# Attention scores and values on quarters of the TensorE array, in a kernel of linear attention and two expert layers

**Profile.** How to read it: one execution, slowest core, us unless ns; L and a number is a source line. 1 busy time by engine, 2 the same in 40 slices (tenths; PEclk the granted TensorE clock), 3 DMA queues, 4 the chain that set the end, 5 groups by cost and what they waited for, 6 DMA issues and landing times.

```text
span 883.0 us, 13379 instructions
## 1 busy us (share of the span) xinstructions
PE 876.8 (99%) x5280; PEld 736.2 (83%) x5280; DVE 401.1 (45%) x706; ACT 286.5 (32%) x579; POOL 4.6 (1%) x17
## 2 busy tenths in 40 slices
PE   8999999999999999999999999999999999999998
PEld 7999988888888888888888888888888888888886
DVE  7987674445555444431242454243342343333232
ACT  4643232223223222322433433332322323322332
POOL 2000000000000000000000000000000000000000
PEclk9999999999999999999999999999999999999999
DMA  7866554233334421214411300200200200000000
GB/s 235 301 174 174 152 127 122 78 78 115 87 87 113 137 80 43 78 29 127 143 41 49 108 1 1 72 0 1 72 1 0 72 1 1 36 1 1 36 0 37
DMA packets 79310, 66.47 MB, mean 75 GB/s; under 512 B 46480, under 2 KB 65008, under 8 KB 79248
## 3 DMA queue, kind: packets, MB, share of 16 engines
q1 hardware_dynamic: 79120, 65.42, 24.9%
q0 software_dynamic: 128, 0.20, 0.1%
HBM read 46.20 MB, written 14.68 MB: 69 GB/s over the span
## 4 chain that ended last, share of the span: by engine, by line
PE 96%; DVE 1%; DMA 1%; SPq 1%; issue 1%; ACT 0%; DVEq 0%
PE acc_ps L491 44%; PE up_ps L474 14%; PE up_ps L473 14%; PE up_ps L475 14%; PE bank_a L401 3%; PE bank_t L435 1%; PE bank_t L428 1%; PE up_ps L435 1%; PE up_ps L451 1%; DMA stage<-w_in 1%; PE up_ps L508 0%; DMA att_in<-alpha 0%; DVE kk L675 0%; SPq L265 0%; SPq L250 0%
## 5 line engine op out<-in xcount | busy, mean ns | idle before, releaser
L491 PE MATMUL acc_ps<-g_hi,wout_hi 128*128 128x512 f32 (+1 forms) x624 | 235.2, 377 | 0.1
L473 PE MATMUL up_ps<-x_hi,win_hi 128*128 128x512 f32 (+1 forms) x624 | 232.7, 373 | 0.0
L491 PE MATMUL acc_ps<-g_hi,wout_lo 128*128 128x512 f32 (+1 forms) x624 | 232.7, 373 | 0.0
L491 PE MATMUL acc_ps<-g_lo,wout_hi 128*128 128x512 f32 (+1 forms) x624 | 232.6, 373 | 0.0
L474 PE MATMUL up_ps<-x_lo,win_hi 128*128 128x512 f32 (+1 forms) x624 | 232.6, 373 | 0.0
L475 PE MATMUL up_ps<-x_hi,win_lo 128*128 128x512 f32 (+1 forms) x624 | 232.5, 373 | 0.0
L745 DVE TENSOR_TENSOR h<-h 128x512 f32<-128x512 f32 x96 | 66.4, 692 | 243.4 <-ACT h L589 243.4
L751 DVE TENSOR_TENSOR g_lo<-h,g_hi 128x512 fp32r<-128x512 f32 (+1 forms) x208 | 133.3, 643 | 89.8 <-ACT g_hi L584 89.8
L582 ACT ACTIVATE h<-up_ps 128x512 f32<-128x512 f32 (+1 forms) x112 | 60.1, 537 | 271.3 <-PE up_ps L475 265.5
L589 ACT ACTIVATE h<-up_ps 128x512 f32<-128x512 f32 x96 | 57.4, 598 | 262.9 <-PE up_ps L475 262.9
L491 PEld LDWEIGHTS acc_ps<-g_hi,wout_hi 128*128 128x128 f32 x624 | 117.4, 188 | 21.9 <-DVE wout_lo L767 0.3
(11 more groups left out here) (96 smaller groups left out, 490.3 us busy)
## 6 DMA issues: line engine op xcount, KB each, us to landing
att_in<-alpha SPq DMA_DIRECT2D x24, 258.5 KB, 3.3
att_in<-k SPq DMA_DIRECT2D x24, 256.0 KB, 3.7
att_in<-q SPq DMA_DIRECT2D x24, 256.0 KB, 4.2
stage<-w_in SPq DMA_DIRECT2D x16, 384.0 KB, 5.3
stage<-w_out SPq DMA_DIRECT2D x16, 384.0 KB, 4.2
turned_dram<-y SPq DMA_DIRECT2D x20, 256.0 KB, 4.1
kk_tok<-turned_dram SPq DMA_DIRECT2D x80, 64.0 KB, 2.7
att_in<-v SPq DMA_DIRECT2D x24, 192.0 KB, 3.0
```

The costliest lines, as they stand in the source:

```text
L473: pe.matmul(bank, win_hi[:, c, w], x_hi[:, c, cols], start=(c == 0), stop=False)
L491: last = pe.matmul(acc_ps[c][:, wide], a, b, start=(m == 0 and i == 0), stop=(m == MT - 1 and i == 2))
```

**Starting point.**

- time, median of 3: 884.73 us
- the profiled execution: 884.75 us, span 883.0 us
- TensorE matmul (PE) busy: 876.8 us, 99%
- TensorE weight load (PEld) busy: 736.2 us, 83%
- VectorE (DVE) busy: 401.1 us, 45%
- ScalarE (ACT) busy: 286.5 us, 32%
- granted TensorE clock: full in all 40 slices
- chain that ended last: PE 96%
- of it scores L401 / decayed and values L428, L435: 3% / 1% for each bank named

**Task.**

```python
for t in range(S):
    state = alpha[:, :, t, :, None] * state + einsum('bhd,bhe->bhde', k[:, :, t], v[:, :, t])
    y[:, :, t] = einsum('bhd,bhde->bhe', q[:, :, t], state)
x = y.transpose(0, 2, 1, 3).reshape(B * S, H * D)
h = x @ moe_w_in;   x = (h * tanh(softplus(h))) @ moe_w_out
h = x @ moe2_w_in;  out = (maximum(h, 0) ** 2) @ moe2_w_out
```

**Modification.** A chunk's 128 positions are treated as two halves of 64. Scores are computed for one half of the keys at a time: 64 columns of weights, going to one half of a bank's partitions, against all 128 queries for the early keys and against the late 64 queries alone for the late keys. Values take 64 keys as rows at a time, in the same way. For odd pairs the halves are exchanged, so that two pairs occupy four quarters of the array; v is reordered on the host, and the turned keys (on VectorE) and the transposes follow it. Masks and scores are 192 columns for a group of two pairs instead of 2 x 128. In the loop the order becomes: decayed product, scores of group 0, values of the early keys, scores of group 1, values of the late keys, state update. TensorE waits for the decayed products to be done before the early values, and for the early values before the late ones. The causal mask is built in four steps by GpSimd, after the other constants.

```diff
-                for p in range(PAIRS):
-                    for row, bank in ((0, room.a), (HP, room.b)):
-                        last = pe.matmul(bank[:, p, :], room.kk[row:row + HD, p, :],
-                                         room.qq[row:row + HD, p, :], start=True, stop=True)
+                for late in range(2):
+                    for p in (2 * g, 2 * g + 1):
+                        keys, to = slice(late * HP, (late + 1) * HP), (late + p) % 2 * HP
+                        cols = slice(late * P, late * P + P - late * HP)
+                        for row, bank in ((0, room.a), (HP, room.b)):
+                            last = pe.matmul(bank[to:to + HP, g, cols], room.kk[row:row + HD, p, keys],
+                                             room.qq[row:row + HD, p, late * HP:P], start=True, stop=True)
...
-                pe.wait_ge(v_loaded[slot], loads(s) * Q)
-                for odd in range(2):
-                    for p in range(odd, PAIRS, 2):
-                        for half in range(2):
-                            col = (2 * p + half) * HD
-                            last = pe.matmul(place(p, half), v_in[:, slot, col:col + HD], score[:, half, p, :],
-                                             start=(fresh and p < 2), stop=(p >= 2), skip_group_check=True)
-                    last.then_inc(y_done[odd], 1)
+                    last.then_inc(decayed_done, 1)
+
+            def att_values(s, late):
+
+                room, slot, fresh = room_of(s), s % 2, s % CPB == 0
+                if late == 0:
+                    pe.wait_ge(scorea_ready, s + 1)
+                    pe.wait_ge(scoreb_ready, s + 1)
+                    pe.wait_ge(v_loaded[slot], loads(s) * Q)
+
+                    wait(pe, decayed_done, s - s // CPB)
+                else:
+
+                    pe.wait_ge(first_done, s + 1)
+                cols = slice(late * P, late * P + P - late * HP)
+                for p in range(PAIRS):
+                    row = (late + p) % 2 * HP
+                    for half in range(2):
+                        col = (2 * p + half) * HD
+                        last = pe.matmul(place(room, p, half, late * HP), v_in[row:row + HP, slot, col:col + HD],
+                                         score[row:row + HP, half, p // 2, cols],
+                                         start=(fresh and late == 0 and p < 2), stop=(late == 1 and p >= 2),
+                                         skip_group_check=True)
+                    if late == 1 and p >= 2:
+                        last.then_inc(y_done[p % 2], 1)
+                if late == 0:
+                    last.then_inc(first_done, 1)
...
             for s in range(EARLY):
-                att_scores(s)
+                for g in range(GROUPS):
+                    att_scores(s, g)
                 att_keys(s)
...
-                att_values(s)
+                att_decayed(s)
+                att_values(s, 0)
                 att_state(s)
+                att_values(s, 1)
...
                 up(it)
...
-                if (s := chunk_at(it, VALUES)) is not None:
-                    att_values(s, it)
+                new, s = chunk_at(it, SCORES), chunk_at(it, VALUES)
+                if new is not None and new < TURN:
+                    att_keys(new)
+                if s is not None:
+                    att_decayed(s, it)
+                if new is not None:
+                    att_scores(new, 0)
+                if s is not None:
+                    att_values(s, 0)
+                if new is not None:
+                    att_scores(new, 1)
+                if s is not None:
+                    att_values(s, 1)
                     att_state(s, it)
...
-                dve.transpose(y[:, s % 2, :], room_of(s).kk_flat).then_inc(kk_turned, 1)
+                to = y[:, s % 2, :].rearrange("p (a o t) -> p a o t", o=2, t=P)
+                keys = room_of(s).kk_flat.rearrange("p (a o h t) -> p a o h t", o=2, h=2, t=HP)
+                dve.transpose(to[:, :, 0, :], keys[:, :, 0, :, :]).then_inc(kk_turned, 1)
+                dve.transpose(to[:, :, 1, :], keys[:, :, 1, ::-1, :]).then_inc(kk_turned, 1)
...
-                keep = causal[:, :].rearrange("p (a t) -> p a t", a=1).to_broadcast([P, PAIRS, P])
+                if s == 0:
+                    dve.wait_ge(causal_set, 1)
+                keep = causal[:, :].rearrange("p (a t) -> p a t", a=1).to_broadcast([P, GROUPS, SW])
```

More of the change, by code:

```diff
@@ L20 @@
 HP = 64
+GROUPS = PAIRS // 2
+SW = P + HP
 W = PAIRS * P
@@ L100, in build @@
         kk_tok = sb("kk_tok", [P, PAIRS, P])
-        score = sb("score", [P, 2, PAIRS, P])
+        score = sb("score", [P, 2, GROUPS, SW])
         state, kept = sb("state", [P, PAIRS, HD]), sb("kept", [P, PAIRS, HD])
@@ L109, in build @@
         g_first, f_first = sb("g_first", [P, PAIRS, P]), sb("f_first", [P, PAIRS, P])
-        causal, ident = sb("causal", [P, P]), sb("ident", [P, P])
+        causal, ident = sb("causal", [P, SW]), sb("ident", [P, P])
         up_ps = [ps(f"up_ps{i}", [P, TILE]) for i in range(2)]
@@ L122, in __init__ @@
             def __init__(self, banks, values, inc, kk, qq):
-                self.a, self.b, self.t = (self.pairs(b[:, :]) for b in banks)
+                self.a, self.b = (b[:, 0:GROUPS * SW].rearrange("p (g t) -> p g t", g=GROUPS) for b in banks[:2])
+                self.t = self.pairs(banks[2][:, :])
                 self.y = [b[:, 0:W // 2].rearrange("p (a t) -> p a t", a=PAIRS // 2) for b in values]
@@ L175, in build @@
         half_moved = [sem(f"half_moved{i}") for i in range(2)]
-        const_set, blank_set, ones_set = sem("const_set"), sem("blank_set"), sem("ones_set")
+        const_set, blank_set, ones_set, causal_set = (
+            sem("const_set"), sem("blank_set"), sem("ones_set"), sem("causal_set"))
+        half_causal = sem("half_causal")
         up_done, down_done, acc_done, res_ready = sem("up_done"), sem("down_done"), sem("acc_done"), sem("res_ready")
@@ L190, in build @@
         kept_ready, inc_done, state_ready = sem("kept_ready"), sem("inc_done"), sem("state_ready")
+        decayed_done, first_done = sem("decayed_done"), sem("first_done")
         y_done, y_ready = ([sem(f"y_{x}{i}") for i in range(2)] for x in ("done", "ready"))
@@ L253, in load_values @@
                 wait(sp, inc_done, s - 1)
+                wait(sp, y_done[1], s - 1)
                 sp.dma_start(v_in[:, s % 2, :], v[s // CPB, s % CPB, :, :]).then_inc(v_loaded[s % 2], Q)
@@ L271, in store_keys @@
             def store_keys(s):
-                sp.wait_ge(kk_turned, s - TURN + 1)
+                sp.wait_ge(kk_turned, 2 * (s - TURN + 1))
                 wait(sp, kk_loaded, (s - 1 - TURN) * BLKS * Q)
@@ L385, in att_keys @@
                 wait(pe, state_ready, before(s))
-                for p in range(PAIRS):
-                    last = pe.transpose(room.t[:, p, :], room.kk[:, p, :], ident[:, :])
+                for p in range(0, PAIRS, 2):
+                    pe.transpose(room.t[:, p, :], room.kk[:, p, :], ident[:, :])
+                for p in range(1, PAIRS, 2):
+                    for row in (0, HP):
+                        last = pe.matmul(room.t[row:row + HP, p, :], room.kk[:, p, HP - row:P - row], ident[:, :],
+                                         start=True, stop=True)
@@ L388, in att_keys, with att_scores @@
                 last.then_inc(kkT_done, 1)
-            def att_scores(s):
+            def att_scores(s, g):
                 room = room_of(s)
[L392 to L396, removed]
-                    for odd in range(2):
-                        wait(pe, y_ready[odd], before(s))
-                for p in range(PAIRS):
-                    for row, bank in ((0, room.a), (HP, room.b)):
-                        last = pe.matmul(bank[:, p, :], room.kk[row:row + HD, p, :],
-                                         room.qq[row:row + HD, p, :], start=True, stop=True)
-                last.then_inc(score_done, 1)
@@ L405, in att_values @@
[L405 to L417, removed]
+                if g == 0:
+                    pe.wait_ge(qq_ready, s + 1)
+                    wait(pe, scorea_ready, before(s))
+                    wait(pe, scoreb_ready, before(s))
+                    if s <= EARLY:
+                        for odd in range(2):
+                            wait(pe, y_ready[odd], before(s))
@@ L420, in att_values, with place, att_decayed @@
+                if g == GROUPS - 1:
+                    last.then_inc(score_done, 1)
+            def place(room, p, half, first=0):
+                row = (half + p) % 2 * HP
+                return room.y[p % 2][row:row + HD, p // 2, first:P]
+            def att_decayed(s, it=None):
+                room = room_of(s)
+                if s < EARLY:
+                    pe.wait_ge(scorea_ready, s + 1)
+                    pe.wait_ge(scoreb_ready, s + 1)
+                else:
                     pe.wait_ge(kktok_ready, TURN)
@@ L423, in att_values @@
```

(57 more changed lines are left out.)

**Predicted.** TensorE's queue was taken as the bound; per block 0.35 us from columns plus two shape switches of 0.1, less 0.2 for waits, net 0.35 x 21 = 7.3, less 0.5: 878 us, 872 to 884 in 8 of 10 cases.

**Effect.** Faster: a run takes 0.94% less time than it did.

The changed kernel takes 876.18 us, the median of 4 runs (875.88 to 876.83), against 884.57 us for the kernel before (now 4 runs); the ratio is 0.9906, with a 95% interval of 0.9889 to 0.9923. It is faster by 8.4 us.

The account below looks back on a forecast made before the run.

Parts of the forecast that it names:

- TensorE sets the time, and an instruction of the block costs what it adds to its queue, in program order: Whole kernel: TensorE holds 96% of the chain of waits, so each attention instruction costs what it adds to its queue.
- 21 equal blocks: Attention blocks of the 21 chunks inside the expert layers: each lasts 3.05 us and saves a net 0.35 us.
- Narrow instructions cost nearly as much as wide ones, so 0.15 us is saved: Scores and values, per block: the 32 instructions of 64 columns cost 0.75 us, against 0.9 us at the wide ones' cost.
- the lower bound of 0.45: Scores and values, per block: the 32 instructions of 64 columns cost 0.45 us if columns count.
- Two changes of tile shape go, at 0.1 us each: Attention block: having everything in quarters removes two switches of shape, about 0.1 us each.
- the 2.00 us that I took for scores and values: Attention block before the change: scores 1.09 us and values 0.91 us, to fall from 2.00 to 1.65 us together.
- the 0.35 that I gave to the columns: Scores and values, per block: 1.65 us instead of 2.00, so 0.35 us saved.
- The two waits of the queue for its own results cost 0.2 us a block: Attention block: TensorE waits twice per chunk for its own earlier results, mostly hidden behind scores; 0.2 us charged.
- A few tenths are lost around the loop: First three chunks: nothing stands between decayed product and values, so a few tenths of a us are lost; 0.5 deducted.
- The strongest way to the other side: Attention block: narrow instructions cost as wide ones, both waits empty the queue 0.2 us; block grows 0.1, time 887 us.

**Why the prediction was right.**

The forecast was 878 us, and the kernel took 876.18. The main cause of the gain is the part of the scores and values that is no longer computed, late keys against early queries, all of it above the diagonal: with those columns computed again and the rest of the change kept, the kernel took 883.77 us, 7.6 us more and the same as before the change. In a block, TensorE's attention instructions of one step of the loop, they are worth 0.36 us of the 0.58 saved; the other 0.22 is fewer changes of tile shape and a quicker start. The columns left out only turn into time because two other parts go with them. With the old order of the block the kernel took 886.75 us, and without the exchange of halves 890.03 us, both slower than the kernel before.

Point by point:

- *TensorE sets the time, and an instruction of the block costs what it adds to its queue, in program order.* Right for the time. The block in the loop fell from 3.05 us to 2.47, and from 2.46 to about 1.99 for the three chunks that begin a sequence and have no decayed product. 17 x 0.575 + 3 x 0.475 = 11.2 us, and the sum below needs nothing from the masks on VectorE, which went from 0.68 to 0.55 us each. The forecast multiplied by 21 equal blocks; 17 are whole, three have no decayed product, and the last has no scores. Program order holds loosely: without the exchange of halves, instructions for a free half of the array started ahead of earlier ones for the other.
- *Narrow instructions cost nearly as much as wide ones, so 0.15 us is saved.* This term was too small. I read it off the state update, 16 instructions of 48 columns in 0.46 us, and counted instructions; they run two at a time on all rows, so they are eight steps of 0.06 us and had pointed to the lower bound of 0.45. On quarters four instructions of 64 columns took 0.06 us and four of 128 took 0.11, so the narrow half of the work saves 0.4 us by its steps and not 0.15. Leaving the columns out saved 0.36 us a block (2.83 to 2.47), after what the waits cost.
- *Two changes of tile shape go, at 0.1 us each.* The total came out (with all columns computed the block took 2.83 us, 0.22 less than the 3.05 before), but not by that count. Before, the timeline of TensorE has

```profile
196.84 0.27 PE L401 MATMUL bank_a<-qq,kk 48*128 48x128 f32 x1
...
197.51 0.27 PE L401 MATMUL bank_a<-qq,kk 48*128 48x128 f32 x1
```

  Where a step takes about 0.11 us, the decayed product started 0.21 us after the last scores (197.51 to 197.72), and the first value 0.22 after the last decayed instruction (198.09 to 198.31). Both gaps are gone: in the new order the first score follows the last decayed instruction by 0.11 (193.06 to 193.17). But a gap came in before the state update, 0.15 us where a step takes 0.06 (194.53 to 194.68). So one gap of 0.1 is saved on balance. The other 0.1 is slow first steps: before, the first step of the scores took 0.21 (196.63 to 196.84) and that of the decayed product 0.15 (197.72 to 197.87); now the decayed product stands first and has 0.15 alone (192.70 to 192.85). What makes these steps slow stays open. The Trainium skill, TensorEngine Tiling (Array Packing), Tiling Modes, Key Properties, says that changing the tiling mode drains the engine, and not the mere change of a tile; the gaps agree with it. The forecast's terms for shape came to 0.4 us, 0.2 too much: the 2.00 us that I took for scores and values already held the gap behind the scores and their slow first step, and the new gap was not in the sum. So 0.2 of the 0.35 that I gave to the columns was not theirs.
- *The two waits of the queue for its own results cost 0.2 us a block.* Too much. The early values wait for the decayed products, the late values for the early ones. With scores between, the values start without a gap that shows. Eight steps of 0.11 us and eight of 0.06 make 1.36; from the first score to the state update, less 0.1 for the change of shape, it was 1.41, which leaves 0.05 us for both. The warning itself was right: with the old order, and so nothing between, the two cost 0.58 us and the kernel took 886.75 us, 2.4 more than the kernel before. The first cost 0.34 us, of which the profile shows 0.18 as idle.
- *A few tenths are lost around the loop.* Too small. The first `up` starts at 24.27 us where it had started at 23.70, the step with the scores of the fourth chunk alone is 0.1 us longer, and the last block, which has no scores to put between, takes 2.44 us where it took 1.95. In that last block the first wait stands by name in the changed kernel's timeline:

```profile
383.07 0.28 PE L456 MATMUL up_ps<-qq,kept 48*48 48x128 f32 x2
383.53 0.31 PE L478 MATMUL bank_t<-score,att_in 64*48 64x128 f32 x2 [0.18 <-PE up_ps L456]
```

  Part of the start's loss I had not priced at all: for odd pairs the keys are transposed in two halves. In the first chunk, the changed kernel's timeline of TensorE has

```profile
8.58 0.44 PE L400 MATMUL bank_t<-ident,kk 128*128 128x128 f32 x2
8.95 0.66 PE L403 MATMUL bank_t<-ident,kk 128*64 128x128 f32 x8
9.53 1.16 PE L548 MATMUL up_ps<-ident 128*128 128x128 f32 x8
```

  that is 0.95 us from 8.58 to 9.53, where four instructions had taken 0.49 (8.99 to 9.48).

The ledger of the two profiled executions, in us: loop blocks -11.2, start of the loop +0.6, the fourth chunk's step +0.1, last block +0.5, and +0.9 between 60.6 and 70.4, where TensorE once stood still for 0.68 us in the middle of an `up`, with no wait that the profile names. They add up to -9.1, against -8.8 measured between the spans; the remaining 0.3 lies in hundredths in the stretches between the blocks. The stop of 0.68 us shows neither in the kernel before nor in the three variants that each undo one part of the change; what caused it stays open.

So the direction and its cause were right, and that the forecast came within 2 us is luck in part, as errors offset each other: the gain of the columns was put too low and the cost of the waits too high, by about 0.4 us a block together; the changes of shape were counted 0.2 us too high; and what is lost outside the blocks was put at 0.5 us and came to 2.1, of which the stretch with the stop is 0.9. The strongest way to the other side, where narrow instructions cost as much as wide ones and both waits empty the queue, was a real one in its second half alone: the waits did empty the queue when the order was undone.

**What to carry to other kernels.**

Cutting matmuls that already run as two halves of the array into quarters gains nothing by itself here; it gains when it lets columns be left out, and when the wide and the narrow work falls evenly on the quarters. Count columns for each quarter; the busiest one gives a lower estimate of the time (without the exchange it gave 0.40 us of the 0.64 lost). A product that waits for an earlier one of the same queue needs independent work between them: here 0.33 to 0.36 us of scores hid two waits that alone cost 0.34 and 0.24, more than the columns saved. That work had the same tile shape; no run shows what work of another shape would do.

**What the runs showed that was not expected.**

- Narrow float32 instructions cost their columns down to 64, at four in 0.06 us, where four of 128 took 0.11: neither weight loads nor issue showed as a limit, with 32 instructions of each kind in a block.
- Instructions for a free quarter start beside ones that stand ahead of them in the program and occupy another: without the exchange, 64-column scores for the right half started at 200.26 us, together with the first wide ones for the left half at 200.24 (the next wide ones, which stand ahead of them in the program, started at 200.35), and the first value followed the first score by 0.36 us, where four wide steps of 0.11 and four narrow ones of 0.055, one after the other, make 0.66. The Trainium skill, TensorEngine Tiling (Array Packing), Tiling Modes, Key Properties, says that tiles operate independently; this trace agrees.
